# Attention scan on one core: r and k also loaded feature-major, 48-row and 48-column matmuls in place of 128-wide padded ones

## The edit

The host lays out r and k a second time, feature-major (`rk_turned`, 48 rows for even and 48 for odd heads of a tile). They are loaded into partitions 0 to 47 and 64 to 111 of `rkT`; VectorE scales both in place by `gT`. The turning on TensorE and ScalarE's copies go. Scores and r times state become one matmul per head over 48 rows, of even heads in the lower and of odd heads in the upper half of the rows, each half with a PSUM bank of its own. k times v becomes one matmul per head into 48 output partitions, lower or upper half; the state has no zero blocks any more. y takes two banks, one for even and one for odd heads. The decay and the addition of the state are one VectorE instruction per pair. The bonus times v moves from GpSimd to ScalarE as eight instructions; the setup of the biases moves from VectorE to GpSimd. x is turned two tiles behind and the logits three tiles behind.

```diff
-        r_pad = take("r_pad", [P, 3, H, DP])
-        k_pad = take_xh("k_pad", [P, RING, H, DP], 0)
-        rT = take("rT", [P, 3, NPAIR, P])
-        kT = take("kT", [P, 3, NPAIR, P])
-        rTd = take("rTd", [P, 2, NPAIR, 2, P])
-        aT = take("aT", [P, 2, H, P])
-        state = take("state", [P, 2, NPAIR, 2 * D])
-        ssum = take("ssum", [P, NPAIR, 2 * D])
-        w128 = take("w128", [P, NPAIR, 2 * D])
-        rdecay = take("rdecay", [P, H, D])
+        rkT = take("rkT", [P, RING, 2, NPAIR, P])
+        gT = take("gT", [P, 2, NPAIR, P])
+        k_s = take_xh("k_s", [P, 2, DM], 0)
+        aT = take_xh("aT", [P, 2, 2, NPAIR * P], 2 * DM)
+        state = take("state", [P, 2, NPAIR, D])
...
-        PR, PK, PA, PY, PKV, PX, PL = 0, 1, 2, 4, 5, 6, 7
+        PS, PY, PKV, PX, PL = 0, 2, 5, 6, 7
+        PR, PK, PA = 0, 1, 2
+        ROWS = DP + D
...
+                if isinstance(i, int) and i < RING:
+                    sp.wait_ge(zeros_set[i // 2], 1)
+                wait_from_first(sp, y_done, i - RING + 1)
+                sp.nop(nofuse=True)
                 wait_from_first(sp, vb_ready, i - RING + 1)
-                wait_from_first(sp, y_done, i - RING + 1)
+                sp.nop(nofuse=True)
+                if c < CB - 1:
+                    wait_from_first(sp, kv_done, (b - 1) * (CB - 1) + c + 1)
+                sp.nop(nofuse=True)
+                for n in range(2):
+                    src = rk_turned[bass.ds(i * 2 + n, 1), :, :].rearrange("a d n -> (a d) n")
+                    sp.dma_start(rkT[DP * n:DP * n + D, c].rearrange("p w a t -> p (w a t)"), src).then_inc(rkT_in[c], 16)
                 src = rkv[bass.ds(i * P, P), :]
                 sp.dma_start(rkv_sb[:, c, :], src).then_inc(rkv_in[c], 16)
...
+            pool.memset(aT, 0.0).then_inc(aT_zeroed, 1)
+            for c in range(1, RING // 2):
+                pool.memset(rkT[:, 2 * c:2 * c + 2], 0.0).then_inc(zeros_set[c], 1)
...
+            def token_products(b, c, i):
+
+                kv = rkv_sb[:, c, DM:2 * DM]
                 pool.wait_ge(rkv_in[c], (b + 1) * 16)
-                wait_from_first(pool, t_done, i * 2 - 5)
-                pool.tensor_tensor(r_pad[:, c % 3, :, 0:D], rv, rdecay, ALU.mult).then_inc(rk_scaled, 1)
-                wait_from_first(pool, y_done, i - RING + 1)
-                pool.tensor_tensor(k_pad[:, c, :, 0:D], kv, kdecay, ALU.mult).then_inc(rk_scaled, 1)
-
-            scale_rk(0, 0, 0)
-
-            def tile(b, c, i):
-                if not (isinstance(i, int) and i + 1 >= NT):
-                    scale_rk(b + (c + 1) // CB, (c + 1) % CB, i + 1)
+                if c < CB - 1:
+                    wait_from_first(pool, kv_done, b * (CB - 1) + (0, -1, 1, 2, 3)[c])
+                    pool.tensor_tensor(k_s[:, c % 2, :], kv, kdecay.rearrange("p h d -> p (h d)"),
+                                       ALU.mult).then_inc(ks_ready, 1)
...
-            def copy_rk(i, c):
-                wait_from_first(act, y_done, i - 2)
-                act.wait_ge(t_done, i * 2 + 1)
-                turned = ps[:, PR, :].rearrange("p (a t) -> p a t", a=NPAIR)
-                act.activation(rT[:, c % 3], turned, ACT.Copy)
-                wait_from_first(act, a_done, i - 1)
-                for n in range(2):
-                    rows = slice(DP * n, DP * n + DP)
-                    last = act.activation(rTd[rows, c % 2, :, n, :], turned[rows], ACT.Copy)
-                last.then_inc(rkT_copied, 1)
-                act.wait_ge(t_done, i * 2 + 2)
-                act.activation(kT[:, c % 3].rearrange("p a t -> p (a t)"), ps[:, PK, :], ACT.Copy).then_inc(rkT_copied, 1)
-
-            def finish_x(i, c):
+            act.wait_ge(decay_tr, 1)
+            act.activation(kdecay, ps[:, PS, :].rearrange("p (h d) -> p h d", h=H)[:, :, 0:D],
+                           ACT.Copy).then_inc(decay_ready, 1)
+
+            def v_bonus(i, c):
+                act.wait_ge(bonus_ready, i + 1)
+                wait_from_first(act, x_ready, i - 1)
+                for h in range(H):
+                    last = act.activation(vb[:, c % 2, h, :], rkv_sb[:, c, 2 * DM + h * D:2 * DM + (h + 1) * D],
+                                          ACT.Copy, scale=bonus[:, c % 2, h:h + 1])
+                last.then_inc(vb_ready, 1)
...
+                static = isinstance(i, int)
+                v_bonus(i, c)
+                if not (static and i < 1):
+                    store_x(i - 1, c - 1)
+                if not (static and i < 2):
+                    copy_xT(i - 2, c)
...
+            dve.tensor_tensor(gk, gT[:, 1], wpow[:, 7, :].unsqueeze(2).to_broadcast([P, NPAIR, P]),
+                              ALU.mult).then_inc(decay_T, 1)
+
+            def scale_rkT(b, c, i):
+                dve.wait_ge(rkT_in[c], (b + 1) * 32)
+                turned = rkT[0:ROWS, c].rearrange("p w a t -> p (w a t)")
+                dve.tensor_tensor(turned, turned, gT[0:ROWS].rearrange("p w a t -> p (w a t)"),
+                                  ALU.mult).then_inc(rkT_scaled, 1)
...
-                pkv = ps[:, PKV, 0:NPAIR * 2 * D].rearrange("p (a d) -> p a d", a=NPAIR)
                 dve.wait_ge(kv_done, nth + 1)
                 wait_from_first(dve, y_done, i)
                 if c == 0:
-                    dve.tensor_tensor(ssum, pkv, state[:, 0], ALU.bypass).then_inc(z_summed, 1)
+                    dve.tensor_copy(state[0:ROWS, 1].rearrange("p a d -> p (a d)"),
+                                    ps[0:ROWS, PKV, 0:NPAIR * D]).then_inc(z_ready, 1)
                 else:
                     dve.wait_ge(z_ready, nth)
-                    dve.tensor_tensor(ssum, pkv, state[:, c % 2], ALU.add).then_inc(z_summed, 1)
-                dve.wait_ge(z_summed, nth + 1)
-                dve.tensor_tensor(state[:, (c + 1) % 2], ssum, w128, ALU.mult).then_inc(z_ready, 1)
+                    for a in range(NPAIR):
+                        last = dve.scalar_tensor_tensor(out=state[0:ROWS, (c + 1) % 2, a, :], in0=state[0:ROWS, c % 2, a, :],
+                                                        scalar=wpow[0:ROWS, 7, a:a + 1],
+                                                        in1=ps[0:ROWS, PKV, a * D:(a + 1) * D], op0=ALU.mult, op1=ALU.add)
+                    last.then_inc(z_ready, 1)
...
-                dve.tensor_tensor(x_sb[:, c % 2, :], ps[:, PY, 0:DM],
-                                  vb[:, c % 2].rearrange("p h d -> p (h d)"), ALU.add).then_inc(x_ready, 1)
+                dve.tensor_tensor(x_sb[:, c % 2, :].rearrange("p (a n d) -> p n a d", a=NPAIR, n=2),
+                                  ps[:, PY:PY + 2, 0:NPAIR * D].rearrange("p n (a d) -> p n a d", a=NPAIR),
+                                  vb[:, c % 2].rearrange("p (a n) d -> p n a d", n=2), ALU.add).then_inc(x_ready, 1)
...
+            mask(0, 0)
             sum_bonus(0, 0)
-            mask(0, 0)
 
             def tile(b, c, i):
-                if not (isinstance(i, int) and i + 1 >= NT):
-                    sum_bonus(i + 1, c + 1)
+                static = isinstance(i, int)
+                if not (static and i < 1):
+                    make_x(b, c - 1, i - 1)
+                if not (static and i + 2 >= NT):
+                    scale_rkT(b + (c + 2) // CB, (c + 2) % CB, i + 2)
+                if not (static and i + 1 >= NT):
                     mask(i + 1, c + 1)
                 if c < CB - 1:
                     update_state(b, c, i)
-                if not (isinstance(i, int) and i == 0):
-                    take_logits(i - 1)
-                if isinstance(i, int) and i == START_AT:
+                if not (static and i + 1 >= NT):
+                    sum_bonus(i + 1, c + 1)
+                if static and i == 3:
+                    dve.wait_ge(pool_const, 2)
+                if not (static and i < 3):
+                    take_logits(i - 3)
...
-            def turn(i, c):
-
-                for n, (pad, at, bank) in enumerate(((r_pad, c % 3, PR), (k_pad, c % RING, PK))):
-                    pe.wait_ge(rk_scaled, i * 2 + n + 1)
-                    wait_from_first(pe, rkT_copied, i * 2 - 1 + n)
-                    for a in range(NPAIR):
-                        last = pe.transpose(ps[:, bank, a * P:(a + 1) * P],
-                                            pad[:, at, 2 * a:2 * a + 2, :].rearrange("p h d -> p (h d)"), ident[:, :])
-                    last.then_inc(t_done, 1)
+            for a in range(NPAIR):
+                last = pe.transpose(ps[:, PS, a * P:(a + 1) * P], gk[:, a, :], ident[:, :])
+            last.then_inc(decay_tr, 1)
+            pe.wait_ge(decay_ready, 1)
+            pe.wait_ge(ps_zeroed, 1)
+
+            def rows(n):
+                return slice(DP * n, DP * n + D)
 
             def scores(i, c):
 
-                pe.wait_ge(rkT_copied, i * 2 + 2)
+                pe.wait_ge(rkT_scaled, i + 1)
                 wait_from_first(pe, masked, i * 2)
                 for a in range(NPAIR):
```

(120 more changed lines are left out.)

67 lines of the change are left out of this document (21 added, 46 removed).

## The program it belongs to

```python
def _attn_ref(r, k, v, w, u):            # r, k, v: (4, 8, 768, 48)
    for t in range(S):
        kt, vt, rt = (k[:, :, t], v[:, :, t], r[:, :, t])
        cur = np.einsum('bhd,bhe->bhde', u[None] * kt, vt)
        y[:, :, t] = np.einsum('bhd,bhde->bhe', rt, state + cur)
        state = w[None, :, :, None] * state + np.einsum('bhd,bhe->bhde', kt, vt)
    ...
def _moe_ref(x, modality_id, w_gate, modality_bias, w1, w2):
    logits = x @ w_gate + modality_bias[modality_id]
    e_idx = np.argmax(logits, axis=1)
    ...
        out[mask] = gate_w[mask, None] * (np.maximum(x[mask] @ w1[e], 0.0) @ w2[e])
def _moe2_ref(x, w1, w2, w3, w_out):
    return np.maximum(np.maximum(x @ w1, x @ w2), x @ w3) @ w_out
```

## Where the time went without the edit

| what | value |
|---|---|
| time, median of 3 | 819.25 us (818.74 to 820.02) |
| span of the profiled execution | 813.8 us |
| TensorE matmul busy in the whole span | 742.8 us (91%) |
| VectorE, ScalarE, GpSimd busy | 280.7, 244.3, 259.3 us |
| 60 to 80 us (attention): TensorE, VectorE, ScalarE, GpSimd busy | 19.42, 13.07, 9.35, 14.48 of 20 us |
| 60 to 80 us: transfer engines' busy share, rate | 0.40, 126 GB/s |
| last tile's logits | 192.82 us from the start of the span |

### Profiler output for the unedited kernel

The page is one execution under the profiler, slowest core; times in us unless marked ns, Lnnn a source line. Parts: engine busy times, 40 slices in busy tenths (PEclk is TensorE's granted clock), DMA queues, the critical chain, the costliest instruction groups (busy, mean ns, idle before and its releaser), DMA issues.

```text
span 813.8 us, 13757 instructions
## 1 busy us (share of the span) xinstructions
PE 742.8 (91%) x4217; PEld 665.9 (82%) x4218; DVE 280.7 (34%) x499; ACT 244.3 (30%) x431; POOL 259.3 (32%) x298
## 2 busy tenths in 40 slices
PE   2999999994179999998999994999999999999998
PEld 2899999993059999997999992889888898888987
DVE  7756555545862222234222221221211213112020
ACT  2444443422052222334322223321313213132121
POOL 6977767723331111110111105430312303123021
PEclk9999999995579999999999996999999999999999
DMA  7244443702143111124111102001101110001101
GB/s 244 69 155 124 153 133 105 243 31 92 57 158 113 40 39 41 46 66 147 39 48 39 39 30 87 11 30 39 30 22 37 30 39 29 27 31 29 39 0 40
DMA packets 29445, 56.36 MB, mean 69 GB/s; under 512 B 6832, under 2 KB 21296, under 8 KB 29408
## 3 DMA queue, kind: packets, MB, share of 16 engines
q1 hardware_dynamic: 18560, 34.85, 13.0%
q0 software_dynamic: 3648, 11.21, 4.8%
q10 hardware_dynamic: 7200, 9.83, 3.3%
HBM read 39.76 MB, written 16.12 MB: 69 GB/s over the span
## 4 chain that ended last, share of the span: by engine, by line
PE 87%; DVE 5%; DMA 3%; issue 3%; ACT 1%; POOL 1%; ACTq 0%; DVEq 0%; SPq 0%; POOLq 0%
PE ps L1207 61%; PE ps L1107 5%; PE ps L1130 5%; PE ps L1126 3%; PE ps L1098 3%; PE ps L1233 3%; PE ps L1114 2%; PE ps L1152 2%; PE ps L1198 1%; DMA xg<-x_rows,idx_now 1%; PE ps L1139 1%; PE ps L1259 1%; DMA stage<-in_w 1%; DVE totp L916 1%; DVE ob L963 0%
## 5 line engine op out<-in xcount | busy, mean ns | idle before, releaser
L1207 PE MATMUL ps<-yTh,minw_hi 128*128 128x512 f32 x324 | 129.3, 399 | 1.2 <-DVE yTl L1052 1.2
L1207 PE MATMUL ps<-yTh,minw_lo 128*128 128x512 f32 x324 | 127.4, 393 | 0.0
L1207 PE MATMUL ps<-yTl,minw_hi 128*128 128x512 f32 x324 | 127.4, 393 | 0.0
L572 POOL TENSOR_TENSOR h2l<-max,h2h 128x512 fp32r<-128x512 f32 x36 | 46.5, 1293 | 203.7 <-ACT h2h L724 203.7
L1059 DVE TENSOR_TENSOR max<-ps,max 128x512 f32<-128x512 f32 x36 | 24.9, 692 | 181.9 <-PE ps L1207 181.9
L1207 PEld LDWEIGHTS ps<-yTh,minw_hi 128*128 128x128 f32 x324 | 61.5, 190 | 13.7 <-DVE yTl L1052 1.6
L1207 PEld LDWEIGHTS ps<-yTh,minw_lo 128*128 128x128 f32 x324 | 61.5, 190 | 13.1
L1207 PEld LDWEIGHTS ps<-yTl,minw_hi 128*128 128x128 f32 x324 | 61.6, 190 | 12.2
L511 POOL COPY idx_now<-idx_i 128x1 int32 (+1 forms) x29 | 5.4, 185 | 205.0 <-PE ps L1198 188.8
L1207 PE MATMUL ps<-w2h,hTh 128*128 x208 | 69.9, 336 | 0.9 <-DVE hTl L1033 0.9
L1207 PE MATMUL ps<-w1h,xTh 128*128 (+1 forms) x162 | 67.1, 414 | 3.5 <-ACT xTh L641 2.4
(11 more groups left out here) (192 smaller groups left out, 1387.9 us busy)
## 6 DMA issues: line engine op xcount, KB each, us to landing
rkv_sb<-in_rkv SPq DMA_DIRECT2D x24, 576.0 KB, 4.2
y_rows<-y_sb ACTq DMA_DIRECT2D x26, 192.0 KB, 1.9
x_rows<-y_sb ACTq DMA_DIRECT2D x24, 192.0 KB, 2.9
stage<-in_w SPq DMA_DIRECT2D x9, 512.0 KB, 4.1
out<-o_sb SPq DMA_DIRECT2D x24, 192.0 KB, 1.9
stage<-in_m_in SPq DMA_DIRECT2D x9, 384.0 KB, 3.2
stage<-in_w SPq DMA_DIRECT2D x6, 576.0 KB, 3.9
y_rows<-later SPq DMA_DIRECT2D x8, 192.0 KB, 3.6
```

The lines of the kernel that those rows point to most:

```text
L572: pool.tensor_tensor(h2l[:, f, :], max2[:, f % 2, :], h2h[:, f, :].bitcast(F32), ALU.subtract).then_inc(h2lo, 1)
L1207: last = pe.matmul(out_ap, a(k), b(k), start=(k == 0 and n == 0), stop=(k == chunks - 1 and n == 2))
```

## Expected

TensorE's work was taken to bound the attention before, and a 6.2 us chain each tile after the change. Saving 0.95 us over 24 tiles, 23 us, plus about 4 at the start takes 819.25 to 792 us, range 773 to 808.

## On the chip

New time over old: 1.0725, so slower.

The changed kernel takes 878.23 us (median of 4 runs, 876.62 to 882.11), the kernel before 819.63 us beside it. The ratio is 1.0725 (95% interval 1.0691 to 1.0759). It is slower by about 59 us.

What follows compares the result with a forecast made beforehand.

Steps and rivals of the forecast that it cites:

- TensorE's own work bounds the attention: In the attention, TensorE's own work was taken as the bound, with 7.13 us from one attend to the next.
- the change cuts this work to some 5.5 us a tile: TensorE's attention work falls to some 5.5 us a tile: no 0.90 us turning, scores about 0.9, k times v near 0.8.
- the price of a pass can be taken from before: On TensorE, any pass with 128 weight columns was priced at 0.1 us, from the logits' passes in the kernel before.
- a chain of 6.2 us through VectorE and x bounds the tile: From one attend's end to the next, 3.4 us of dependent steps, then attend 2.5; with weight splitting 6.2 us a tile.
- The saving: In the attention, 0.95 us less for each of 24 tiles, 23 us in all.
- The way to a slower kernel, 838 us: In the attention, halves not side by side and chain gaps lowering TensorE's clock: 8 us tiles, about 838 us; slower 0.09.
- the start saves 4 us: At the start, without copies, padding and VectorE's bias work, about 4 us more would be saved.
- the stages behind only shift: The stages behind the attention were expected only to shift, so 819.25 minus 27 gave 792 us.

## Review

### Why the prediction was wrong

The forecast was 792 us, 27 us faster; measured were 878.23 us, 59 us slower.

**The main cause.** The changed attention ran at 1.2 GHz from its first pass to its last, where the attention before had 2.4 GHz from 22.1 to 185.9 us. A tile takes 9.88 us in place of 7.13. Most of this comes from the score matmuls on 48 of the array's rows. It is shown from both sides. When the kernel before was given nothing but scores on 48 rows, the same instructions in the same order, its attention ended at 351.9 us instead of 193.0, with tiles of 14.25 us. When the changed kernel got its full-row, block-diagonal scores back and nothing else, the clock rose to 0.81 on average from 20 to 210 us and the attention ended at 208.4 us instead of 256.3: 48 of the 63 us lost. With the number of score matmuls kept and only their rows raised to 128 it ended at 210.9 us.

**That TensorE's own work bounds the attention: right, before and after.** In the changed kernel it is busy for 143.23 of the 150 us from 30 to 180 us, before for 148.25.

**That the change cuts this work to some 5.5 us a tile: right at full clock.** In a run of the changed kernel with two extra matmuls a tile, its own passes took 5.57 us where the clock was up: scores 1.09, r times state 1.02, scores times v 1.92, k times v 0.49, turning x 0.39, logits 0.66. The halves of the array do work side by side. Sixteen score passes on 48 rows take 1.09 us, and the same sixteen on all 128 rows 1.96 us. The Trainium skill says in "TensorE: Matmul & The Clock Gate", Part 3 on packing small matmuls, that matmuls in different row groups run at once; the trace agrees for the scores, with a factor of 1.8.

**That the price of a pass can be taken from before: the step that failed.** Every term of the sum for TensorE's work, 5.5 us a tile, came from rows at 2.4 GHz, and the forecast took for granted that the clock would stay there. At 1.2 GHz the same groups sum to 9.88 us. This replaces the 6.2 us a tile that the forecast counted with. Against the 14.25 us that the tile of before takes at 1.2 GHz, the change still saves work; it lost the clock that the padded work had bought. The Trainium skill states in "TensorE: Matmul & The Clock Gate", section "What's actually happening", that throttling is the default and that activity releases it. The trace agrees that the low clock is the default (both kernels start at it). The runs add that a busy TensorE is not enough: in the kernel before with scores on 48 rows it was busy for 188.84 of the 190 us from 20 to 210 and stayed at 1.2 GHz.

**That a chain of 6.2 us through VectorE and x bounds the tile: not tested as such.** With the clock down, TensorE's passes covered nearly all of it. Where the clock was up, in the run with scores on 128 rows, tiles with r times state took 6.37 and 7.07 us from one score-times-v to the next, with a wait of 0.63 us for x in the longer one. So the wait exists, but the changed kernel was never seen for a whole tile at full clock without extra work. The saving was also counted too high: it was taken as 7.13 less 6.2 us for all 24 tiles, while the first tile of each batch has no r times state, and the mean from the first score-times-v of the kernel before (27.30 us) to its last (185.12 us) is 6.86 us a tile.

**The way to a slower kernel, 838 us: the clock was named, with the wrong reason and size.** It named the clock, but made it depend on gaps in TensorE's work and on halves that do not overlap. The halves overlap, and gaps are not needed: with a dense start and two extra matmuls a tile the clock fell at 49.4 us within 17.64 us of unbroken work, and with one extra full-row matmul a tile and full-row scores and r times state it stayed up across a wait of 1.64 us. A burst of dense matmuls ahead of the first scores got the clock up, and it fell again at 25.2 us; that kernel took 881.03 us. The forecast also gave this case tiles of 8 us, and the passes at 1.2 GHz take 9.88.

**That the start saves 4 us and the stages behind only shift.** The stages behind take 618.7 us against 620.8, so they shifted. The start saved more than 4 us: the first scores begin at 13.95 us instead of 20.18, with both kernels still at 1.2 GHz, and the first score-times-v at 20.65 instead of 27.30.

**What stays open.** It was shown that the rows of the scores make most of the difference, and that extra fp32 matmuls on all rows help; it was not shown how much each kind of pass contributes. Four bf16 matmuls a tile left the attention's end at 258.5 us, and two moved it to 279.4 us; they mostly ran at the low clock themselves, and why they did not raise it is open. Putting the scores alone back to the block-diagonal form gave 831.01 us, r times state as well 822.78 us, and one more fp32 matmul of 512 columns a tile, whose result nobody reads, on top of it 809.02 us, 0.9904 (0.9877 to 0.9931) of the kernel before, with the clock up from 24 to 184 us.

### What to carry to other kernels

Before replacing padded matmuls by thin ones on part of the array, ask what keeps TensorE's clock up: the padded form, zeros included, held 2.4 GHz, while the thin form did less and ran at 1.2 GHz. Check it by the length of passes that the change doesn't touch, and if they have doubled, keep the widest matmuls dense or place one dense matmul where TensorE would wait. Here 0.86 us of unread work a tile turned 822.78 us (one run) into 809.02 us (median of seven).

### What was unexpected

- 48 rows instead of 128 in one of the matmul groups, 1.7 of 7.1 us a tile, kept the clock at 1.2 GHz through the whole attention, which ended at 351.9 us against 193.0.
- A raised clock fell under unbroken work: in the changed kernel with a dense start and two extra matmuls a tile TensorE was busy for all of the 17.64 us from 38.96 us on, and the clock fell at 49.4 us.
- The profile's clock row reads full speed ahead of the first change that the trace holds. In the changed kernel this covers 297 us, in which TensorE's passes ran at half.
- Four bf16 matmuls of 512 columns a tile left the attention's end at 258.5 us, two fp32 ones of the same columns, also four passes, brought it to 219.0 us.
- k times v into 48 output partitions, lower and upper half in turn, takes 0.49 us for sixteen passes, 0.03 us each, where eight passes of 96 columns took 0.87.
